# Denominator squares added on VectorE instead of by GpSimd-issued transfers, with twelve numerator slots and reordered tile steps

**Profiler page.** One profiled execution on the slowest core, in us unless ns is written; L12 is line 12 of the kernel. 1 busy time (PEld: TensorE's weight loads), 2 busy tenths in 40 slices (PEclk: granted clock), 3 DMA queues, 4 the chain that ended last, 5 costly groups with the idle time before them and its releaser, 6 DMA issues.

```text
span 1467.3 us, 31562 instructions
## 1 busy us (share of the span) xinstructions
PE 1344.7 (92%) x13368; PEld 1185.6 (81%) x13368; DVE 1186.3 (81%) x1396; ACT 1102.9 (75%) x1445; POOL 477.5 (33%) x341
## 2 busy tenths in 40 slices
PE   6889989999899999999999999999998999997877
PEld 5678778898788889888788888888897888877765
DVE  7667688897988979798897989789797877777775
ACT  4376778788678878877887887788787777777765
POOL 0544243433414343341534333153433313100011
PEclk9999999999999999999999999999999999999987
DMA  8122523543343254434325443532444243233310
GB/s 226 38 60 44 119 46 57 124 84 101 78 94 94 53 121 84 107 72 104 84 54 120 84 114 65 116 77 55 112 84 114 63 115 72 43 80 73 69 37 17
DMA packets 66382, 123.02 MB, mean 84 GB/s; under 512 B 6976, under 2 KB 39106, under 8 KB 66240
## 3 DMA queue, kind: packets, MB, share of 16 engines
q0 software_dynamic: 19520, 65.02, 24.3%
q1 hardware_dynamic: 46576, 55.75, 12.8%
q10 hardware_dynamic: 144, 0.23, 0.1%
HBM read 37.87 MB, written 16.52 MB: 37 GB/s over the span
## 4 chain that ended last, share of the span: by engine, by line
PE 34%; ACT 18%; DVE 17%; issue 15%; DMA 14%; POOL 1%; ACTq 0%; DVEq 0%; POOLq 0%
DMA work<-work 14%; PE acc L537 13%; PE ring L462 6%; ACT work L756 6%; PE ring L479 5%; PE ring L467 5%; ACT work L755 5%; ACT work L748 3%; DVE u L1071 3%; DVE work L1113 2%; DVE work L1079 2%; DVE work L1097 2%; DVE work L1104 2%; ACT u L742 2%; DVE work L1083 1%
## 5 line engine op out<-in xcount | busy, mean ns | idle before, releaser
L537 PE MATMUL acc<-out_w,work 64*128 64x192 f32 x4096 | 419.5, 332 | 20.2 <-DVE work L1113 11.4
L537 PEld LDWEIGHTS acc<-out_w,work 64*128 64x128 f32 x4096 | 357.7, 191 | 55.9 <-DVE work L1113 15.6
L1233 POOL DMA_DIRECT2D work<-work x128 | 115.2, 900 | 744.6 <-ACT work L756 730.7
L537 PE MATMUL acc<-out_w,u 64*128 64x192 f32 x3072 | 316.8, 330 | 1.2
L1071 DVE TENSOR_TENSOR u<-ring,u 128x512 f32<-128x512 f32 (+1 forms) x204 | 134.0, 657 | 214.4 <-ACT u L742 206.4
L537 PEld LDWEIGHTS acc<-out_w,u 64*128 64x128 f32 x3072 | 272.6, 191 | 20.5 <-PE acc L537 5.1
L748 ACT ACTIVATE work<-ring,coef 128x512 f32<-128x512 f32 (+1 forms) x272 | 213.7, 786 | 99.6 <-PE ring L483 81.3
L742 ACT ACTIVATE u<-ring 128x512 f32<-128x512 f32 (+1 forms) x204 | 116.3, 570 | 131.2 <-PE ring L483 130.5
L1113 DVE SCALAR_TENSOR_TENSOR work<-work,coef 128x1024 f32<-128x1024 f32 (+1 forms) x136 | 211.8, 1558 | 0.1
L1083 DVE SCALAR_TENSOR_TENSOR work<-work,coef,ring 128x512 f32<-128x512 f32 (+1 forms) x272 | 194.9, 716 | 9.7
L462 PE MATMUL ring<-xt,gate_w 64*128 64x512 f32 (+1 forms) x612 | 185.1, 408 | 18.9 <-DVE work L1083 15.5
(11 more groups left out here) (103 smaller groups left out, 2859.1 us busy)
## 6 DMA issues: line engine op xcount, KB each, us to landing
work<-work POOLq DMA_DIRECT2D x120, 512.0 KB, 4.9
window<-in_x_dram SPq DMA_DIRECT2D x14, 960.0 KB, 9.2
out_dram<-zsb SPq DMA_DIRECT2D x15, 384.0 KB, 9.3
x_turned<-blocks SPq DMA_DIRECT2D x52, 96.0 KB, 2.0
y_turned<-y_stage SPq DMA_DIRECT2D x52, 96.0 KB, 2.0
xt<-x_turned SPq DMA_DIRECT2D x13, 256.0 KB, 4.4
xt<-x_turned SPq DMA_DIRECT2D x26, 128.0 KB, 5.7
yt<-y_turned SPq DMA_DIRECT2D x13, 256.0 KB, 3.0
```

What stands on the lines that cost most here:

```text
L537: last = nc.tensor.matmul(dst, src[rows, b * P:(b + 1) * P], w[rows, i, :], start=i == 0 and half == 0 and n == 0, stop=i == last_i and ha ...
```

**Timings so far.**

| what | before |
|---|---|
| median of 3 runs | 1469.58 us (1467.19 to 1470.32) |
| profiled execution: time | 1469.26 us |
| profiled execution: span | 1467.3 us |
| TensorE matmul busy | 1344.7 us (92%) |
| VectorE busy | 1186.3 us (81%) |
| ScalarE busy | 1102.9 us (75%) |
| GpSimd busy | 477.5 us (33%) |
| mean granted TensorE clock | 0.966 of full speed |

**Reference program.**

```python
def _attn_ref(x, weight_gen):
    w = softmax(weight_gen)                     # over the 7 taps
    out = np.einsum('bshk,bskhg->bshg', w, x_unf)

def _moe_ref(x, w_gate, w_val, w_out):          # 8192 tokens, 192 -> 1536 -> 192
    gate = 1.0 / (1.0 + np.exp(-(x @ w_gate)))
    return gate * (x @ w_val) @ w_out

def _moe2_ref(x, w_in, w_out, a, b):            # 8192 tokens, 192 -> 2048 -> 192
    h = x @ w_in
    h2 = h * h
    h3 = h2 * h
    P = a[0] + a[1] * h + a[2] * h2 + a[3] * h3
    Q = 1.0 + np.abs(b[0]) * np.abs(h) + np.abs(b[1]) * h2
    return (P / (Q + 1e-06)) @ w_out
```

**Change tried.** The adding transfer and its semaphore are gone. VectorE adds the squares of a pair with one tensor_tensor of 128x1024, right behind the numerators of that pair, and ScalarE's reciprocal root waits for it; the last tile keeps its additions on GpSimd. The numerator ring grows from ten to twelve columns, and the room for it comes from putting `x_side` on top of `prod`. VectorE's quotient of the second pair comes before the numerators instead of between them; in three quarters of four the reciprocal comes ahead of the middle `gated`; the softmax steps, the turning of x blocks and the low parts of x take other places. On ScalarE the absolute value and square always come before the linear term, and `exponential` and `x_high` move. `quadratic` waits for the linear term alone.

```diff
--- before.py
+++ after.py
@@ -39,7 +39,7 @@
 B_LAG = 16
 OFF2 = 5
 NU = 4
-NPAIRS = 5
+NPAIRS = 6
 
 
 def moe_kernel(nc, x, weight_gen, w_gate, w_val, w_out1, w_in, w_out2, coef_a, coef_b, out):
@@ -150,7 +150,7 @@
         blocks32 = sb("blocks32", [P, J * D])
         ys = [sb(f"ys{n}", [P, T // 2], F32R) for n in range(2)]
 
-        x_side = sb("x_side", [P, J * 2 * DB])
+        x_side = prod[:, :, :].rearrange("p j d -> p (j d)")[:, 0:J * 2 * DB]
 
         y_stage = sb("y_stage", [P, J * D])
         ysb, y_side = y_stage[:, 0:J * DA], y_stage[:, J * DA:J * D]
@@ -274,7 +274,7 @@
         s_t2 = sem("quadratic_ready")
         s_t3 = sem("cubic_ready")
         s_late_q = sem("late_denominator_ready")
-        s_added = sem("square_added")
+        s_q = sem("denominator_ready")
         s_inverse = sem("inverse_root_of_beta_ready")
         s_root = sem("root_of_beta_step")
         s_first_top = sem("first_part_of_unit_done_by_upper_rows")
@@ -755,23 +755,19 @@
                 nc.scalar.activation(den(n), bank("2", p, half), ACT.Abs, scale=coef[:, 6:7])
                 nc.scalar.activation(sqr(n), bank("2", p, half), ACT.Square, scale=coef[:, 8:9]).then_inc(s_abs, 1)
 
-            def hidden(p, linear_first=False):
+            def hidden(p):
 
                 if not 0 <= p < N2 // 2:
                     return
                 for n in (2 * p, 2 * p + 1):
-                    if linear_first:
-                        linear(n)
-                        terms(n)
-                    else:
-                        terms(n)
-                        linear(n)
+                    terms(n)
+                    linear(n)
 
             def rsqrt(q):
                 if not 0 <= q < 4 * NCH:
                     return
                 if 2 * q < LATE_PAIR:
-                    act.wait_ge(s_added, 16 * (2 * q + 2))
+                    act.wait_ge(s_q, 2 * q + 2)
                 else:
                     act.wait_ge(s_late_q, 2 * q + 2 - LATE_PAIR)
                 nc.scalar.activation(sqr(4 * q, 4), den(4 * q, 4), ACT.Abs_reciprocal_sqrt,
@@ -866,15 +862,17 @@
                     y_copy(k // 4 - 1)
                 rsqrt_squared(q - 1)
                 sigmoid(m + 2)
-                if k % 4 == 1 and k > OFF2:
+                if k % 4 == 0:
                     exponential(k // 4 + 2)
-                if k % 4 == 3:
+                    if k // 4 - 1 not in TURNED:
+                        y_high(k // 4 - 1)
+                if k % 4 == 3 and k // 4 + 1 not in TURNED:
                     x_high(k // 4 + 1)
-                if k % 4 == 0 and k // 4 - 1 not in TURNED:
-                    y_high(k // 4 - 1)
-                hidden(p, linear_first=True)
+                hidden(p)
                 hidden(p + 1)
                 if k % 4 == 2:
+                    if k // 4 + 1 in TURNED:
+                        x_high(k // 4 + 1)
                     z_copy((k - 10) // 4)
                 if k % 4 == 0 and k // 4 - 1 in TURNED:
                     y_high(k // 4 - 1)
@@ -1072,10 +1070,7 @@
 
             def quadratic(n):
 
-                if k < TAIL_AT and n % 4 < 2:
-                    dve.wait_ge(s_abs, n + 1)
-                else:
-                    dve.wait_ge(s_t1, n + 1)
+                dve.wait_ge(s_t1, n + 1)
                 nc.vector.tensor_tensor(num(n), bank("2", n // 2, n % 2), num(n), ALU.mult).then_inc(s_t2, 1)
 
             def cubic(n):
@@ -1089,6 +1084,12 @@
                 for n in (2 * p, 2 * p + 1):
                     quadratic(n)
                     cubic(n)
+
+            def add_square(p):
+                if not 0 <= p < LATE_PAIR:
+                    return
+                dve.wait_ge(s_abs, 2 * p + 2)
+                nc.vector.tensor_tensor(den(2 * p, 2), den(2 * p, 2), sqr(2 * p, 2), ALU.add).then_inc(s_q, 1)
 
             def newton_product(p):
                 if not 0 <= p < N2 // 2:
@@ -1177,29 +1178,37 @@
                 if k % 4 == 1 and k // 4 - 1 in TURNED:
                     y_low(k // 4 - 1)
                 newton_product(p - 3)
-                reciprocal(p - 3)
-                gated(m + 1)
+                if k % 4 == 1:
+                    gated(m + 1)
+                    reciprocal(p - 3)
+                else:
+                    reciprocal(p - 3)
+                    gated(m + 1)
                 if k % 4 == 0:
                     y_turn(k // 4 - 1)
                 quotient(p - 3)
-                gated(m + 2)
-                if k % 4 == 0 and k // 4 - 1 not in TURNED:
-                    y_low(k // 4 - 1)
-                newton_product(p - 2)
-                reciprocal(p - 2)
-                if k % 4 == 0:
-                    for step in range(2):
-                        soft(k // 4 + 2, step)
                 if k % 4 == 1:
                     for step in range(2, 6):
                         soft(k // 4 + 2, step)
                 if k % 4 == 2:
-                    x_turn((k + 1) // 4 + 1)
+                    x_turn(k // 4 + 1)
+                    soft(k // 4 + 3, 0)
                 if k % 4 == 3:
+                    if k // 4 + 1 in TURNED:
+                        x_low(k // 4 + 1)
+                    soft(k // 4 + 3, 1)
+                gated(m + 2)
+                if k % 4 == 0 and k // 4 - 1 not in TURNED:
+                    y_low(k // 4 - 1)
+                if k % 4 == 3 and k // 4 + 1 not in TURNED:
                     x_low(k // 4 + 1)
+                newton_product(p - 2)
+                reciprocal(p - 2)
+                quotient(p - 2)
                 numerators(p)
-                quotient(p - 2)
+                add_square(p)
                 numerators(p + 1)
+                add_square(p + 1)
             for k in range(TAIL_AT, NK):
                 p = 2 * (k - OFF2)
                 if k == TAIL_AT:
@@ -1226,19 +1235,9 @@
             nc.gpsimd.affine_select(out=ident[:, :], in_=ident[:, :], compare_op=ALU.not_equal, fill=1.0,
                                     base=0, pattern=[[-1, P]], channel_multiplier=1).then_inc(s_ident, 1)
 
-            def add_square(p):
-                if not 0 <= p < LATE_PAIR:
-                    return
-                pool.wait_ge(s_abs, 2 * p + 2)
-                pool.dma_start(den(2 * p, 2), sqr(2 * p, 2), accum_op=ALU.add).then_inc(s_added, 16)
-
             for k in range(4 * EARLY - 5, TAIL_AT + 1):
                 c, part = divmod(k + 5, 4)
-                p = 2 * (k - OFF2)
-                add_square(p - 1)
                 for step in range(4):
-                    if step == 3:
-                        add_square(p)
                     if c < NCH and 4 * part + step < MIXES:
                         mix(pool, c, 4 * part + step)
             for p in range(LATE_PAIR, N2 // 2):
```

**Forecast.** TensorE was taken as the nearest bound, with the loss in its loop with VectorE and ScalarE. About 0.25 us less a quarter over some 60 quarters, 15 us, gave 1455 us, between 1425 and 1492 us.

**Effect.** Run time went up by 3.1%.

The changed kernel takes 1513.26 us (median of four executions; one of the four took 3929.72 us in a slow state, the ratio leaves it out, and the median of the other three is 1511.91 us). Against the kernel before (1468.38 us) the ratio is 1.031, with a 95% interval of 1.027 to 1.035: 3.1% slower. The forecast was 1455 us, 1425 to 1492 us.

The account below looks back on a forecast made before the run.

Parts of the forecast that it names:

- The bounds: Middle quarter of about 21.2 us: TensorE nearest bound, busy 20.1 us, VectorE 17.8 us; VectorE waits for ScalarE's sigmoids.
- the loss of 1.1 us a quarter: Middle of the kernel: 21.2 us quarter against TensorE's 20.1 us busy, placed in the loop of TensorE, VectorE and ScalarE.
- The price of the additions: Two 128x1024 VectorE additions a quarter, 1.15 to 1.3 us each, raising VectorE by 2.3 to 2.6 to 20.1 to 20.4 us.
- The step that failed: Middle quarters: about 0.25 us less each, about 20.9 us; over some 60 quarters 15 us, so 1455 us.
- freeing GpSimd of the issues: On GpSimd: no longer issuing the 120 adding transfers, listed among the change's effects without a size of its own.
- The way to the other side: VectorE additions stretched to 1.8 us while GpSimd mixes: 21.4 us a quarter, about 1490 us; slower by over 0.2%: 0.39.
- the twelve slots: Numerator ring: twelve slots let ScalarE run further ahead of the output product; no separate size given.

**Why the prediction was wrong.**

The changed kernel is 3.1% slower (1513.26 us against 1468.38 us) because GpSimd's mixing lost the waits that had spread it. Its 13 operations now run in one go in one quarter of four; VectorE's operations with both operands in SBUF take turns with them and stretch, up to double (2.45 us for 1.22 us); that quarter takes 29.7 us instead of about 20. The proof is a kernel with the change whole and only waits added on GpSimd where the transfers had been issued: 1420.38 us, 93 us faster than the changed kernel and 3.1% below the kernel before. A second proof from the other side: with the mixing cut to a quarter of its tokens and its waits still missing, 1410.07 us.

From the kernel before (about 1469 us) to the changed one the time can be followed in three steps that were each measured. Additions instead of transfers, with GpSimd still waiting at the old places and everything in the old order: 1446.14 us, 23 us less. The same without these waits: 1490.86 us, 45 us more. The new order with twelve slots on top: 1513.26 us, 22 us more. The last step is a loss only because the waits are gone, since with them the new order gains 26 us; put the other way, the waits are worth 93 us in the new order and 45 us in the old one. Why the new order suffers more from mixing in one go stays open.

Point by point:

- The bounds. The prediction took the loss of 1.1 us a quarter to lie in the loop of TensorE, ScalarE and VectorE around the shared PSUM banks, and the removal of the transfers to shorten it. The direction held wherever GpSimd's mixing kept its place. In the old order the exchange brought 23 us (1446.14 us), in the new order with the old waits 78 us (1498.56 against 1420.38 us), and in a schedule with the mixing beside the numerators 56 us (1463.19 against 1406.76 us); there VectorE's waits for sigmoids fell from 206.4 to 64.7 us in 900 us. The gain was even under-sized: 15 us were forecast.
- The price of the additions. 1.15 to 1.3 us each were forecast; 1.32 us in the mean were measured, 1.22 us undisturbed. VectorE's busy time a quarter is 21.0 us (842 us over 40 quarters, counted by 80 quotients) against 20.1 to 20.4 us forecast; the excess is again stretched operations. Cutting the additions to 64 of 1024 elements, from 1.32 to 0.32 us each, brought only 9.5 us (1503.78 us), so their length is not the cause.
- The step that failed: "about 0.25 us less a quarter, about 20.9 us; over some 60 quarters". It multiplied an average quarter, but three quarters of four had about 20.1 us before and kept them, and the fourth went from about 25.0 to 29.7 us and more. Nine tiles in the middle took 90.2 us each against 85.2 us before, 22.5 us a quarter instead of the 20.9 us forecast, and these nine alone make the 45 us. The sum left out that the removed issues were also the places at which GpSimd waited for ScalarE, 9.9 and 10.7 us in the stretch shown of the trace before; freeing GpSimd of the issues was written down as a gain.
- The way to the other side. The prediction named the right pair of engines (operations on SBUF stretched while GpSimd mixes) but let it act through the new additions, 1.8 us each, evenly, and stopped at 1490 us. The additions were stretched by less than a tenth in the mean (1.32 us for 1.22 us). In the long quarter of one tile the two of them cost 1.0 us more than undisturbed and the older operations on SBUF alone 9 us more.
- The order of steps and the slots. The prediction gave the order no price and counted the twelve slots as a help. The order has a price that depends on the rest: without GpSimd's waits the old order with the additions took 1490.86 us, 22 us less than the new one; with the waits (paced) 1446.14 us, 26 us more than the new one with its twelve slots; beside the transfers the new order cost 30 us (1498.56 us against 1469.68 us with the slots alone, which in turn did not differ measurably from the kernel before). Putting the low parts of x back to their old place made the changed kernel slower (1539.32 us) and the paced one hardly (1426.07 us), and ScalarE's output copy ahead of the high parts of x went with 12 us less in the fastest schedule (0.5% by the ratios, whose intervals overlap slightly) and 12 us more beside the transfers. So the place of that copy does not explain the loss of the new order beside the transfers, and the place of the low parts was not tried there. That loss stays open.

**What to carry to other kernels.**

Before removing an instruction from an in-order engine, ask what its wait was holding back: the work behind it will run earlier and in one piece, and may fall on an engine that shares something with it. Price a change by the quarters it makes unequal, not by an average one. Where GpSimd and VectorE both have work, try to start GpSimd's when VectorE turns to operations with an operand in PSUM, and see that its input has arrived by then: with both done (1406.76 us), and ScalarE's output copy moved forward, this change became 4.7% faster than the kernel before (1394.68 us) instead of 3.1% slower.

**What the runs showed of the hardware.**

- VectorE and GpSimd took turns on operations whose operands all lay in SBUF. In one stretch of the changed kernel a 128x1024 VectorE operation ended 1.07 us after GpSimd's, GpSimd's 128x768 addition 1.68 us after VectorE's, the next VectorE operation 1.08 us after that and GpSimd's multiplication 1.40 us later, so that both showed 2.4 to 2.7 us for 1.2 to 1.8 us of work. VectorE operations with one operand in PSUM kept 0.68 and 0.75 us through it.
- What it costs depends on where the two meet, and a mean length hides it. With the mixing in one go the reciprocal took 1.56 us in the mean and the low part of x 2.09 us; in the old rhythm 1.38 and 0.68 us, at 1513.26 and 1420.38 us.
- The granted clock of TensorE was 0.89 in the quarter in which TensorE was idle for 4.7 of 29.7 us, and 1.00 in the three behind it, with 0.3 to 1.4 us idle each. The clock did not set the length of that quarter: VectorE was busy for 28.7 us of it. Nor did the clock go by the sum of idle time: over 400 to 1300 us it was 0.99 with the transfers put back (71.6 us idle) and 0.95 with the additions alone in the old order (57.1 us idle).
